# Turned tiles read straight from PSUM banks of their own, paired last downs, and the low parts of x by VectorE

## The edit

Six tiles are turned into six PSUM banks, instead of two banks by turns, and the banks are those of the products that come next (x, y and z banks and the banks 6 and 7). The tiles are not copied to `xr`: ScalarE makes the high parts, and VectorE the sums and the low parts, from the banks; only the quarter 12 is still copied, so that a sum has one operand in SBUF. The products wait until the tile in their bank has been read.

For three tiles (`JOINED` = 4, 2, 5) the last two expert downs go into one bank as one accumulation of twelve matmuls, and VectorE adds it once. This saves one `add_tile` for each of these tiles and block.

For the first two tiles in each half the high and the low parts of all four sums are made by one instruction each ("T"); VectorE makes all low parts of these operands, where GpSimd made those of "22" and "T3". The order of the turn-over is new. In the last maxout unit of a block two downs come later, and the operands of the next block are made earlier, spread over the maxout units; its "11" gets a place of its own (`xc1`).

```diff
-    return "pool" if i < 2 and name == "A" and i == 0 or i % 2 + (i == 0) and name in ("22", "T3") else "dve"
+    return "pool" if i == 0 and name in ("A", "22", "T3") else "dve"
...
-order += [("d", n - 1, 4), *prep, ("d", n, 0), *prep_s, ("d", n, 3), ("turn", b, 0), ("d", n - 1, 2), ("turn", b, 3),
-          ("d", n, 1), *operands(i, "hA0 lA0"), ("d", n - 1, 5), *operands(i, "tT10 tT20 hT10 hT20 h220"), ("turn", b, 1),
-          ("d", n, 2), *operands(i, "tT30 tT40 lT10 hT30 hT40 hA1"),
-          ("d", n, 4), *operands(i, "lT20 lA1 l220 lT30"), ("turn", b, 2),
-          ("d", n, 5), *operands(i, "hA2 lT40 lA2"), ("turn", b, 4),
-          ("m", u, 1), *operands(i, "tT11 tT21 hT11 hT21 h221"), ("turn", b, 5),
-          ("m", u, 2), *operands(i, "tT31 tT41 lT11"), ("m", u + 1, 1),
-          *operands(i, "tT12 hT12 tT22 hT22 lT12 h222 l221 l222 hT31 tT32 hT32 lT21 lT22 lT31 lT32 tT42 hT41 hT42 lT41 lT42")]
+order += [("d", n - 1, 4), *prep, ("d", n, 0), *prep_s, ("d", n, 3), ("d", n, 4), ("turn", b, 0), ("turn", b, 3),
+          *operands(i, "hA0 h220 tT10 tT20 lA0"), ("d", n, 1), ("turn", b, 4), *operands(i, "tT30 tT40 hT0 l220"),
+          ("d", n - 1, 2), ("turn", b, 1), *operands(i, "hA1 h221 lT0"), ("d", n, 2),
+          *operands(i, "tT11 tT21 lA1 tT31 tT41"), ("d", n - 1, 5), ("turn", b, 2), *operands(i, "hA2 hT1 lA2 l221"), ("d", n, 5),
+          ("m", u, 1), *operands(i, "lT1"), ("turn", b, 5), ("m", u, 2), *operands(i, "h222 tT12 hT12 tT22 lT12 hT22 l222 lT22"),
+          ("m", u + 1, 1), *operands(i, "tT32 hT32 tT42 lT32 hT42 lT42")]
...
+def turned_tile(b, t):
+    u = b * UPS + UPS_E
+    bank = {0: x_number(u), 3: 1, 1: x_number(u + 1), 4: 2, 2: 6, 5: 7}[t]
+    return banks[:, bank, :].rearrange("p (k n) -> p k n", n=P)
...
 def maxout_step(u, n, parts, first, last):
+    d = [[], [], *d] if last else d + [[], []]
...
+    if last:
+        steps += [("lo", u, "22"), *d[2], *load_ahead(u), *low["12"], ("m", u, 4), *low["22"], *d[3], ("c", u, "21"),
+                  ("lo", u, "21"), *prep_s]
...
+JOINED = (4, 2, 5)
+def opens_sum(n, t):
+    return n % DOWNS == UPS_E - 2 and t in JOINED
...
 def add_tile(n, t):
+    if opens_sum(n, t):
+        return
...
-def turned_rows(b, t):
-    nc.scalar.activation(xr[:, :, t * P:(t + 1) * P], banks[:, 6 + nth % 2, :].rearrange("p (k n) -> p k n", n=P),
-                         ACT.Copy).then_inc(xr_copied, 1)
+def copy_b12(b, t):
+    nc.scalar.activation(x_block(2 * b + 1, 1, 2, t - TPC), turned_tile(b, t)[:, 0:2, :], ACT.Copy).then_inc(b12_copied, 1)
```

More of the change, by code:

```diff
@@ L89, in build @@
         w1c.append(w1_third)
-        raw_third, _, late_end = place("raw1_2", [P, KT, GF], F32, end)
+        raw_third, _, end = place("raw1_2", [P, KT, GF], F32, end)
         raw1.append(raw_third)
+        xc1, xc1_at, late_end = place("xc_other", [P, 2, 2, CHUNK], F32R, end)
         rows_q, _, end = place("rows_q", [P, 3, H, Dh], F32, acc1_at)
@@ L99, in build @@
         probs_t, _, end = place("probs_t", [P, 2, SCOLS], F32, end)
+        x_ring, x_ring_at, end = place("x_ring", [P, 2, KT, P], F32, end)
+        assert x_ring_at >= xc1_at, "x_ring's place is given up only when x has been spilled"
         assert max(end, late_end, cursor[0]) <= nc.sbuf_usable_end, (end, late_end, cursor[0], nc.sbuf_usable_end)
@@ L226, in maxout_step @@
         def maxout_step(u, n, parts, first, last):
+            second = (u - 1) % UPS == UPS_E
             d = [("d", n, TILES[p]) for p in parts] if n is not None else []
@@ L233, in maxout_step @@
             low = {c: [("mlo", u, c)] if up_of(u)[2] == 2 else [] for c in CORNERS}
-            steps = [*prep, ("m", u, 5)] + ([] if first else [("m", u, 2)]) + \
-                [("c", u, "11"), *d[0], ("m", u, 6), ("lo", u, "11"), *prep_s,
+            d = [[], [], *d] if last else d + [[], []]
+            steps = [*prep, ("m", u, 5)] + ([] if first or second else [("m", u, 2)]) + \
+                [("c", u, "11"), *d[0], ("m", u, 6), ("lo", u, "11"), *([] if last else prep_s),
                  ("m", u, 3), ("c", u, "12"), *d[1], *prep2, ("m", u, 7), ("lo", u, "12"), ("c", u, "22")]
-            steps += [] if last or first else [("m", u + 1, 1)]
-            steps += [*load_ahead(u), ("lo", u, "22"), *low["12"], ("m", u, 4), ("c", u, "21"), ("lo", u, "21"), *low["22"], *low["11"], *low["21"]]
+            if last:
+                steps += [("lo", u, "22"), *d[2], *load_ahead(u), *low["12"], ("m", u, 4), *low["22"], *d[3], ("c", u, "21"),
+                          ("lo", u, "21"), *prep_s]
+            else:
+                steps += [*d[2]] + [("m", u + 1, 2 if first else 1)] + [*load_ahead(u), ("lo", u, "22"), *low["12"], ("m", u, 4), *d[3],
+                          ("c", u, "21"), ("lo", u, "21"), *low["22"]]
+            steps += [*low["11"], *low["21"]]
             if up_of(u)[2] == 2:
@@ L333, in build @@
                 if b and s == 0:
-                    for i, name in ((1, "21"), (5, "T2"), (2, "22"), (6, "T3"), (3, "T4")):
-                        at = step.index(("m", u, i))
-                        step[at + 1:at + 1] = [("xl", 2 * b, name, None)]
+                    for x, lo, hi in ((("m", u, 1), "21", "T2"), (("m", u, 5), "T2", "22"), (("c", u, "11"), "22", "T3"),
+                                      (("m", u, 6), "T3", "T4"), (("lo", u, "12"), "T4", None)):
+                        at = step.index(x)
+                        step[at + 1:at + 1] = [("xl", 2 * b, lo, None)] + ([("xh", 2 * b, hi, None)] if hi else [])
                 if b == 0 and s == 2 * QUARTS:
@@ L364, in build @@
                         step += [("xload", 2 * b + 2)]
[L365 to L380, removed]
+                    if b < NB - 1 and g:
+                        i = 2 * b + 2
+                        extra = {(1, 0): {"11": [("xt", i, "T1", None)]}, (1, 1): {"11": [("xt", i, "T2", None)]},
+                                 (1, 2): {"11": [("xt", i, "T3", None)]}, (2, 0): {"11": [("xt", i, "T4", None), ("xh", i, "11", None)]},
+                                 (2, 1): {"11": [("xl", i, "11", None)]},
+                                 (2, 2): {"11": [("xh", i, "T1", None)], "12": [("xl", i, "T1", None)]}}[g, j]
+                        for c in extra:
+                            at = step.index(("c", u, c))
+                            step[at + 1:at + 1] = extra[c]
+                        if not more:
+                            step += [("xh", i, "21", None)]
                     order += step
@@ L393, in build @@
         turn_number = numbered(x[1:] for x in order if x[0] == "turn")
+        copy_number = numbered(x[1:] for x in order if x[0] == "turn" and x[2] >= TPC)
         def made(numbers, i, name):
-            return max(n for x, n in numbers.items() if x[1] == i and x[2] == name)
+            return max((n for x, n in numbers.items() if x[1] == i and (x[2] == name or x[2] == "T" and name[0] == "T")), default=0)
         def operands_made(engine, i):
@@ L406, in build, with x_number @@
         early_units = EARLY_STEPS + 1
+        def x_number(u):
+            return 0 if u <= early_units or u % 2 == 0 else 5
         def x_bank(u):
-            return banks[:, 0 if u <= early_units or u % 2 == 0 else 5, 0:CHUNK]
+            return banks[:, x_number(u), 0:CHUNK]
         def x_bank_before(u):
@@ L426, in build, with ends_sum @@
                 first_of_chunk.setdefault((x[1], x[2] // TPC), x[2])
-        def d_bank(n, t):
[L429 to L434, removed]
+        JOINED = (4, 2, 5)
+        def opens_sum(n, t):
+            return n % DOWNS == UPS_E - 2 and t in JOINED
+        def ends_sum(n, t):
+            return n % DOWNS == UPS_E - 1 and t in JOINED
+        added = numbered(x[1:] for x in order if x[0] == "d" and not opens_sum(*x[1:]))
+        d_home, d_before, turns_of, last_in = {}, {}, [0], {}
+        for x in order:
+            if x[0] == "d":
+                tile = x[1:]
+                if ends_sum(*tile):
+                    d_home[tile], d_before[tile] = d_home[tile[0] - 1, tile[1]], None
+                else:
+                    own = opens_sum(*tile) and tile[1] == JOINED[0]
+                    d_home[tile] = 6 if own else 3 if tile[0] < EARLY_STEPS else 3 + turns_of[0] % 2
+                    turns_of[0] += tile[0] >= EARLY_STEPS and not own
+                    d_before[tile] = last_in.get(d_home[tile]) if not own else None
+                last_in[d_home[tile]] = added.get(tile)
+        def d_bank(n, t):
+            return banks[:, d_home[n, t], :]
+        def turned_tile(b, t):
+            u = b * UPS + UPS_E
+            bank = {0: x_number(u), 3: 1, 1: x_number(u + 1), 4: 2, 2: 6, 5: 7}[t]
+            return banks[:, bank, :].rearrange("p (k n) -> p k n", n=P)
         turns = [x for x in order[:order.index(("m", 0, 1))] if x[0] in "qkt"]
@@ L481, in columns, with x_block @@
             return slice(0, CHUNK) if part is None else slice(part * P, (part + 1) * P)
```

(109 more changed lines are left out.)

13 lines of the change are left out of this document (6 added, 7 removed).

## The program it belongs to

```python
# mixture: P is the routing table, normalised by 8 Sinkhorn rounds
for e in range(8):
    h = np.maximum(x @ w1[e], 0.0)          # 512 -> 1024
    out += P[:, e:e + 1] * (h @ w2[e])      # 1024 -> 512
# maxout, on x = out
h = np.maximum(np.maximum(x @ w1, x @ w2), x @ w3)   # 512 -> 768
return h @ w_out                                     # 768 -> 512
```

## The kernel as it stood

| | before |
|---|---|
| time, median of 3 (lowest to highest) | 1958.04 us (1957.92 to 1959.72) |
| the profiled execution's own time, and its span | 1960.11 us, 1958.0 us |
| granted TensorE clock, mean | 0.989 |
| TensorE (PE) busy | 1905.0 us, 97% |
| weight load (PEld) busy | 1705.8 us, 87% |
| VectorE (DVE) busy | 1080.9 us, 55% |
| ScalarE (ACT) busy | 805.0 us, 41% |
| GpSimd (POOL) busy | 1234.2 us, 63% |
| TensorE's share of the chain that ended last | 92% |

### One profiled run, no edit

The page is one execution under the profiler, slowest core; times in us unless marked ns, Lnnn a source line. Parts: engine busy times, 40 slices in busy tenths (PEclk is TensorE's granted clock), DMA queues, the critical chain, the costliest instruction groups (busy, mean ns, idle before and its releaser), DMA issues.

```text
span 1958.0 us, 29009 instructions
## 1 busy us (share of the span) xinstructions
PE 1905.0 (97%) x10603; PEld 1705.8 (87%) x10603; DVE 1080.9 (55%) x1775; ACT 805.0 (41%) x1469; POOL 1234.2 (63%) x1246
## 2 busy tenths in 40 slices
PE   8899999999999999999999999899999999999998
PEld 7788888888888888889888888798888888988797
DVE  3555775555556575555555555657555555555655
ACT  5543334333344443433333434444334343343442
POOL 3544567666665876666666666687666666666582
PEclk8999999999999999999999999999999999999999
DMA  9452222112222313222222222222222221222110
GB/s 208 112 136 66 65 76 76 65 65 65 65 68 74 97 57 95 65 65 65 77 75 65 65 65 65 87 65 98 75 65 65 65 65 65 65 74 77 55 44 33
DMA packets 159644, 146.59 MB, mean 75 GB/s; under 512 B 60944, under 2 KB 130064, under 8 KB 159248
## 3 DMA queue, kind: packets, MB, share of 16 engines
q1 hardware_dynamic: 159504, 144.74, 24.8%
HBM read 136.86 MB, written 7.86 MB: 74 GB/s over the span
## 4 chain that ended last, share of the span: by engine, by line
PE 92%; DVE 4%; POOL 1%; issue 1%; ACT 1%; DMA 1%; SPq 0%; DVEq 0%; ACTq 0%; POOLq 0%
PE banks L1110 15%; PE banks L1111 15%; PE banks L1129 15%; PE banks L1112 15%; PE banks L1131 15%; PE banks L1130 15%; DVE xc L853 1%; PE banks L1051 1%; DVE t_sum L848 1%; PE banks L1074 1%; PE banks L1031 0%; PE banks L1038 0%; PE banks L1066 0%; DMA rows_k<-in_k 0%; DVE h_sb L897 0%
## 5 line engine op out<-in xcount | busy, mean ns | idle before, releaser
L937 DVE SCALAR_TENSOR_TENSOR acc<-banks,prob,acc 128x512 f32<-128x512 f32 x516 | 387.4, 751 | 521.5 <-PE banks L1131 521.3
L1110 PE MATMUL banks<-xc,w1c 128*128 128x384 f32 x1722 | 588.9, 342 | 28.6 <-DVE xc L853 12.7
L1111 PE MATMUL banks<-xc,w1c 128*128 128x384 f32 x1722 | 582.1, 338 | 0.0
L1112 PE MATMUL banks<-xc,w1c 128*128 128x384 f32 x1722 | 580.4, 337 | 0.0
L646 POOL TENSOR_TENSOR w1c<-w_sum,w1c 128x512 fp32r<-128x512 f32 x246 | 320.9, 1326 | 333.7 <-ACT w1c L709 333.7
L1129 PE MATMUL banks<-w2c,h_sb 128*128 128x512 f32 x1260 | 499.7, 397 | 8.2 <-DVE h_sb L915 4.8
L1131 PE MATMUL banks<-w2c,h_sb 128*128 128x512 f32 x1260 | 500.6, 397 | 0.0
L1130 PE MATMUL banks<-w2c,h_sb 128*128 128x512 f32 x1260 | 498.6, 396 | 0.0
L755 ACT ACTIVATE h_sb<-banks 128x384 fp32r<-128x384 f32 x384 | 188.8, 492 | 699.1 <-DVE banks L871 244.5
L652 POOL TENSOR_TENSOR w2c<-raw,w2c 128x512 fp32r<-128x512 f32 x210 | 270.1, 1308 | 227.2 <-ACT w2c L715 227.2
L1110 PEld LDWEIGHTS banks<-xc,w1c 128*128 128x128 f32 x1722 | 324.9, 189 | 74.0 <-issue 20.6
(11 more groups left out here) (89 smaller groups left out, 1555.7 us busy)
## 6 DMA issues: line engine op xcount, KB each, us to landing
raw<-in_moe_w SPq DMA_DIRECT2D x219, 512.0 KB, 4.1
raw<-in_moe_w_out SPq DMA_DIRECT2D x9, 512.0 KB, 3.9
out<-acc SPq DMA_DIRECT2D x18, 256.0 KB, 2.0
rows_q<-in_q SPq DMA_DIRECT2D x16, 256.0 KB, 5.2
rows_k<-in_k SPq DMA_DIRECT2D x16, 256.0 KB, 5.7
rows_v<-in_v SPq DMA_DIRECT2D x16, 256.0 KB, 4.4
x_dram<-x_ring SPq DMA_DIRECT2D x12, 256.0 KB, 3.5
xr<-x_dram SPq DMA_DIRECT2D x2, 1536.0 KB, 6.4
```

The costliest lines, as they stand in the source:

```text
L937: ins = nc.vector.scalar_tensor_tensor(row, y, prob[:, m, e:e + 1], row, ALU.mult, ALU.add)
L1110: nc.tensor.matmul(dst, w_hi, xc[:, at, kt, HI, :], start=opens and kt == 0, stop=False, skip_group_check=True)
L1111: nc.tensor.matmul(dst, w_hi, xc[:, at, kt, LO, :], start=False, stop=False, skip_group_check=True)
L1112: last = nc.tensor.matmul(dst, w_lo, xc[:, at, kt, HI, :], start=False, stop=kt == 1, skip_group_check=True)
```

## On the chip

Run time went down by 1.4%.

The kernel takes 1931.06 us (median of 4 runs, 1927.82 to 1931.91) instead of 1958.14 (median of 4 runs, one more than above): ratio 0.9857, 95% interval 0.984 to 0.9874.

The account below looks back on a forecast made before the run. TensorE, busy 1905 of 1958 us, was taken as the bound, its matmuls unchanged. Some 7 us of low-part waits, 1 to 2 us of bank waits and 4 us from moved downs made 12 us: 1946 us, range 1937 to 1957.

Parts of the forecast that it names:

- The turn-overs: At the three turn-overs, some 7 of TensorE's 12.7 us of waits for low parts of x go, plus 1 to 2 us.
- bank waits: TensorE's 4.5 us of waits for maxima that free a bank, whole run: shortened too, 1 to 2 us won.
- The first wait: First product of a turn-over, which idled 1.96 us in the chain shown: still waits about 1 us.
- The products of the sums: In the turn-overs, the sums' products still wait another 0.5 us.
- The copy's mechanism: Turn-over chain from turned tile to product: taking out ScalarE's 0.58 us copy to xr shortens it, part of the gain.
- VectorE's load: Each turn-over: VectorE loses three adds of rows, gains GpSimd's six low parts of 0.42 us each; work stays about level.
- The way to the slower side: VectorE's queue delays adds that free TensorE's banks: each turn-over waits 3 us more, end wins nothing, 1967 us; slower 0.13.
- The downs moved behind the last unit: Ends of blocks: downs behind the last unit's products cover about 4 of the 4.8 us wait for last hidden columns' low parts.

## Review

### Why the prediction was wrong in size

The main cause of the 27.1 us: TensorE stopped standing still at the three turn-overs, the two passages to the next block and the end. By the trace 26.6 us went there: 17.5 us of idle time (25.9 to 8.4), and 9.1 us of busy time (241.3 to 232.2), most of it because the clock no longer stood at its lower level behind the waits. That TensorE bounds the kernel, and where it could gain, was right. Two steps failed: the turn-overs were sized at half of what they gave, and TensorE's busy time was taken as fixed, so that the clock had no term.

**The turn-overs, forecast 8 to 9 us, measured 15 at full clock** (5.0, 5.0 and 5.1; the second gave 6.0, and the 1.0 more is put down to the drop of the clock that it had before). Their waits before summed to 16.5 us, and the forecast took half of them. It had the first product of a turn-over still wait about 1 us and the products of the sums another 0.5 us, so that some 7 of 12.7 us for low parts would go, and 1 to 2 us of the bank waits behind them. The first wait was right (0.8 us instead of 2.0). The products of the sums, which had waited 1.7 us in each turn-over, no longer wait at all, so that 10.2 of the 12.7 us went. The waits in the first maxout unit fell from 5.4 to 0.7 us in the three turn-overs; they were mostly waits for `r_sb` and `m_sb` (0.7, 0.6 and 0.3 us in the first), while the wait for banks that the forecast named, 4.5 us in the whole run, only fell to 3.7. New waits of the turns for VectorE's adds cost 0.3 us each.

Putting single parts back showed that no one of them made it. Of the 5.0 us of the first turn-over the copies account for 2.2, the product of the next unit that fills the wait for VectorE's maxima for 0.8, and the joined downs for 0.6, which is the first product's wait (1.4 us again without them). With these and the last unit's downs undone together, and GpSimd's low parts back, the products of the sums stood for 0.6 us in one turn-over and not at all in the other two, instead of 1.7 us in each: that wait went with the six banks, the new order and the joined instructions on the sums, which kept 1.5 us of the 5.0. Which of the three did it stays open.

**The copy's mechanism.** The forecast took the 0.58 us copy out of a chain through ScalarE to the product. With the copies alone put back the kernel took 1937.67 us, and in the first turn-over the product waited 0.9 us, hardly more than the 0.8 without; the turns waited instead, 2.2 us for VectorE's adds. In part VectorE was slower because both of its operands lay in SBUF beside a working GpSimd: 585 ns for a sum that took 419 ns with an operand in PSUM. The Trainium skill, "GPSIMD Engine Reference", section "1. Specifications", says that GpSimd shares SBUF interfaces with VectorE and that VectorE instructions with two SBUF inputs contend for them; the 585 against 419 ns agree.

**VectorE's load.** That VectorE's work stays about level, and that GpSimd's low parts are no cost it cannot carry, was right: in the kernel with the copies put back, giving these low parts back to GpSimd as well made a turn-over 0.4 us shorter, not longer. The way to the slower side, adds delayed by VectorE's longer queue, did not come; VectorE's busy time fell from 1080.9 to 1067.3 us. The instructions of up to 1.479 us that it counted in the queue are three tiles wide; none of that form runs in the turn-overs, where the longest low part after takes 1.22 us.

**The downs moved behind the last unit, forecast 4 us, measured 4.3** (0.9 at each passage and 2.5 at the end, in the kernel with these downs alone put back early, which took 1936.0 us). This term was right.

**The clock, the missing term.** The forecast took TensorE's 1905 us of busy time as given. In the profile of before the clock stood at 0.50 behind the waits of one turn-over, both passages and the end, 17 us in all (three times 3.4 and once 6.8), and at half the clock at most half of such time is lost: 8.5 us. The measured price is about 7.2 us: 1.0 in the second turn-over (6.0 us won where the first, at full clock, won 5.0), 1.4 and 1.6 in the passages and 3.2 at the end, the last three against the kernel with only the last unit's downs put back early, which idled there as long at full clock. After the change no such stretch lost clock.

That this was no matter of one execution is seen from the mean granted clock. The 270 us ahead of the eleventh expert unit, alike in all kernels, had a clock of 0.95 to 0.97 in the profiles, which makes 0.993 to 0.996 of the whole run. The runs after the change show just that (0.993 to 0.996); the runs of before (0.989 to 0.992) and of the kernel with the copies, GpSimd's low parts, the separate downs, the late product and the early downs all put back (1949.35 us; 0.991 to 0.992) are lower, so they lost clock further on too. But the drop is not certain behind a wait: the first and the third turn-over of before, with the same 2 us wait, kept the full clock, and so did the end and the passages of the kernel with the downs put back early.

The sum by what was measured: 15.1 for the turn-overs at full clock, 4.3 for the downs and 7.2 for the clock, 26.6 us in place of 12, against 27.1.

### What to carry to other kernels

Where TensorE is 97% busy, look up the granted clock behind each of its waits and add what the slow stretch costs to the wait itself; where the clock falls behind it, a wait removed is worth more than its length. Price a boundary by its length less TensorE's busy time in it, rather than by the few waits that lead the list: the first turn-over had 5.5 us of idle time (48.9 less 43.45) and gave 5.0. Here the matmuls of a boundary could run almost without a gap, and several small fills (a product of the next unit, a down moved back, operands read where they are) added up. Where VectorE and GpSimd both worked, an operand left in PSUM spared VectorE a collision, as well as ScalarE a copy.

### What the runs showed of the hardware

- Sums of 128x256 in fp32 on VectorE took 410 to 426 ns with one operand in PSUM and one in SBUF, also while GpSimd was at work. With both in SBUF, in the kernel with the copies, they took 0.87 and 0.95 us when they started during one of GpSimd's sums, 0.41 to 0.42 without; GpSimd's own instruction went from 0.74 to between 0.91 and 1.17 us. In the timeline shown, the instruction that started while the other engine's ran was the longer one: a sum of VectorE at 1833.76, just ahead of GpSimd's at 1833.84, took 0.41 us, and GpSimd's 0.92.
- Waits of 2 us and less sufficed for a drop of the clock to 0.50, which lasted 3.4 or 6.8 us; behind the same waits in other turn-overs of the same execution it did not fall. At the end, with the same two waits, 0, 3.4 and 6.8 us at the lower level made 21.6, 23.2 and 24.8 us.
